# A second pair of PSUM banks, early padding, idle products, and five preparation steps moved from GpSimd to VectorE

### What is the reference?

```python
# recurrence (B=4, H=8, S=768, D=48)
mag = np.sqrt(a_re * a_re + a_im * a_im)
scale = np.minimum(mag, 0.999) / (mag + 1e-06)
for t in range(S):
    S_re, S_im = ar * S_re - ai * S_im + kv, ar * S_im + ai * S_re
    y[:, :, t] = np.einsum('bhd,bhde->bhe', q[:, :, t], S_re)
# dense layer on x = y as (3072, 384)
h = x @ w_in                                   # 384 -> 2048
P = a[0] + a[1] * h + a[2] * h**2 + a[3] * h**3
Q = 1.0 + np.abs(b[0]) * np.abs(h) + np.abs(b[1]) * h**2
x = (P / (Q + 1e-06)) @ w_out                  # 2048 -> 384
# experts: each token goes to the one of the largest logit
expert_idx = np.argmax(xn @ en.T / tau, axis=1)
for e in range(8):
    h = np.maximum(x[mask] @ w1[e], 0.0)       # 384 -> 1024
    out[mask] = gate_w[mask, None] * (h @ w2[e])
```

### What does the change do?

The last unit uses banks 6 and 7 for every other pair of hidden blocks, and the first product waits for the pair before the last one. The padding is written at the start of the last unit from the counts of the first six units, seven tiles for each expert, all by SyncE; the last two scatters come behind it and write over it. The loads of the first rows and the first weights change places. TensorE does 24 small products ahead of the first unit and 16 ahead of the experts, whose results nobody reads. For the first two units the five tensor_tensor steps of the preparation are VectorE's.

```diff
+    NPAD = UNITS * TT + 1
-        H2 = PB[:, 0:2, 0:BLK]
+        def hidden(j, att):
+            n = B_H[0] if att or j % 2 == 0 else B_Y
+            return PB[:, n:n + 2, 0:BLK]
...
-        def pad_rows(eng, half):
-            for e in range(half, E, 2):
-                p = eng.value_load(padi[0:1, e:e + 1], min_val=0, max_val=E * CAP - 128)
-                eng.dma_start(xs[bass.ds(p, 128), :], padrow).then_inc(s_pw, 16)
+        def pad_rows(eng):
+            for e in range(E):
+                p = eng.value_load(padi[0:1, e:e + 1], min_val=0, max_val=E * CAP - NPAD * 128)
+                eng.dma_start(xs[bass.ds(p, NPAD * 128), :].rearrange("(a r) n -> r a n", r=128),
+                              padrow.rearrange("p (o n) -> p o n", o=1).to_broadcast([128, NPAD, ROW])).then_inc(s_pw, 16)
...
# SyncE
-            pad_rows(sp, 0)
+            pad_rows(sp)
...
# GpSimd: prepare() only where ffn is set; ahead of the last unit
+                pool.wait_ge(s_pw, 16 * E)
-            Alongside(prepare(0, 0, ffn=False)).until(NP)
...
# ScalarE
-            act.wait_ge(s_pad, 2)
-            pad_rows(act, 1)
             act.wait_ge(s_pad, 4)
...
             n2 = tile_pairs(act)
-            load_first(0, 0)
-            act.wait_ge(s_sc, 16 * (NTOK // 128))
-            act.wait_ge(s_pw, 16 * E)
+            act.wait_ge(s_pw, 16 * E)
+            act.wait_ge(s_sc, 16 * (NTOK // 128))
             load_rows(0)
+            load_first(0, 0)
...
# VectorE, prepare(); alone is set for units 0 and 1
+                yield spot(1, AFTER_G)
+                if alone:
+                    done(dve, u, "sgn")
+                    V.tensor_tensor(im_sb[:, :, :], im_sb[:, :, :], re_sb[:, :, :], ALU.mult).then_inc(s_pp, 1)
...
+                yield spot(2, AFTER_A)
+                if alone:
+                    done(dve, u, "mag2", "are")
+                    V.tensor_tensor(x[4], x[0], x[4], ALU.add).then_inc(s_pp, 1)
...
+                yield spot(3, AFTER_B)
+                if alone:
+                    done(dve, u, "E", "sim")
+                    V.tensor_tensor(x[4], im_sb[:, :, :], x[4], ALU.mult).then_inc(s_pp, 1)
...
+                yield spot(4, AFTER_G)
+                if alone:
+                    dve.wait_ge(s_qk, (u + 1) * 32)
+                    done(dve, u, "R")
+                    V.tensor_tensor(q_sb[:, :, :], q_sb[:, :, :], x[2], ALU.mult).then_inc(s_pp, 1)
+                    done(dve, u, "iR")
+                    V.tensor_tensor(k_sb[:, :, :], k_sb[:, :, :], x[1], ALU.mult).then_inc(s_pp, 1)
...
# VectorE, last_ffn(), ahead of the last unit (and no longer behind it)
+                dve.wait_ge(s_rd, LEAD + (NU - 2) * NRS)
+                V.tensor_copy(padi[:, :], cnt[:, :]).then_inc(s_pad, 1)
...
# TensorE
-                    pe.wait_ge(s_t3, LEAD + n)
+                    pe.wait_ge(s_t3, LEAD + n - (0 if att or j == 0 else 1))
...
+                    if not ffn and j == 0:
+                        pe.wait_ge(s_bad, u + 1)
+                        keep_busy(24)
...
+            def keep_busy(n):
+                for _ in range(n):
+                    mm(PB[:, B_X2[0], 0:128], ones[:, :], ident[:, :], start=True, stop=True)
...
             pe.wait_ge(s_pad, 4)
+            keep_busy(16)
```

More of the change, by code:

```diff
@@ L496, in _, with prepare @@
             pool.tensor_scalar(efall[:, :, :], eoff[:, :, :], -1.0 / CAP, float(E), ALU.mult, ALU.add).then_inc(s_cst, 1)
-            def prepare(b, h, ffn=True):
+            def prepare(b, h):
                 u = b * UNITS + h
@@ L503, in tt @@
                 def tt(j, o, a, c, op=ALU.mult):
-                    if ffn:
-                        pool.wait_ge(s_q, (u - 2) * NP + j + 1)
+                    pool.wait_ge(s_q, (u - 2) * NP + j + 1)
                     pool.tensor_tensor(o, a, c, op).then_inc(s_pp, 1)
@@ L544, in unit @@
                 nb, nh = (b, 1) if h == 0 else (b + 1, 0)
-                other = Alongside(prepare(nb, nh, ffn) if prep else iter(()))
+                other = Alongside(prepare(nb, nh) if prep and ffn else iter(()))
                 routes = ffn and not (isinstance(u, int) and u == 1)
@@ L699, in back, with front @@
                 f(pair(ms, j), pair(ms, j), ACT.Exp, scale=-1.0).then_inc(s_rq, 1)
-            def front(v, j):
+            def front(v, j, att):
                 n = v * NP + j
+                H2 = hidden(j, att)
                 act.wait_ge(s_h, n + 1)
@@ L727, in unit @@
                     if ffn:
-                        front(u - 1, j)
+                        front(u - 1, j, att)
                     other.until(spot(j + ahead, AFTER_F))
@@ L809, in _ @@
             n2 = tile_pairs(act)
+            act.wait_ge(s_pw, 16 * E)
+            act.wait_ge(s_sc, 16 * (NTOK // 128))
+            load_rows(0)
             load_first(0, 0)
-            act.wait_ge(s_sc, 16 * (NTOK // 128))
-            act.wait_ge(s_pw, 16 * E)
-            load_rows(0)
             act.wait_ge(s_xg, 16)
@@ L846, in prepare @@
                 x = X[h]
+                alone = isinstance(u, int) and u < 2
                 def stt(o, a, y, c, op0, op1=ALU.mult):
@@ L1216, in _ @@
             dve.wait_ge(s_rd, LEAD + NU * NRS)
-            V.tensor_copy(padi[:, :], cnt[:, :]).then_inc(s_pad, 1)
             V.tensor_tensor(pacc[:, :], cnt[:, :], eoff[:, 0, :], ALU.subtract).then_inc(s_pl, 1)
@@ L1350, in scan, with first_product @@
                 recurrence(pe, u, run)
-            def first_product(v, h, j):
+            def first_product(v, h, j, att):
                 n = v * NP + j
+                H2 = hidden(j, att)
                 if not (isinstance(v, int) and v == 0 and j == 0):
-                    pe.wait_ge(s_t3, LEAD + n)
+                    pe.wait_ge(s_t3, LEAD + n - (0 if att or j == 0 else 1))
                 for i in (2 * j, 2 * j + 1):
                     for k in range(KT):
-                        ins = mm(PB[:, B_H[i % 2], 0:BLK], win_sb[:, k, i * 128:(i + 1) * 128], xT[:, h, k, :],
+                        ins = mm(H2[:, i % 2, :], win_sb[:, k, i * 128:(i + 1) * 128], xT[:, h, k, :],
                                  start=(k == 0), stop=(k == KT - 1))
@@ L1412, in unit @@
                     if ffn:
-                        first_product(u - 1, 1 - h, j)
+                        first_product(u - 1, 1 - h, j, att)
                     if att and 2 * j + 1 < STEPS:
```

### What does the profiler show before the change?

How to read it: one execution, slowest core, us unless ns; L and a number is a source line. 1 busy time by engine, 2 the same in 40 slices (tenths; PEclk the granted TensorE clock), 3 DMA queues, 4 the chain that set the end, 5 groups by cost and what they waited for, 6 DMA issues and landing times.

```text
span 1189.2 us, 15625 instructions
## 1 busy us (share of the span) xinstructions
PE 1063.5 (89%) x5234; PEld 771.5 (65%) x5235; DVE 644.0 (54%) x1084; ACT 545.7 (46%) x723; POOL 164.7 (14%) x112
## 2 busy tenths in 40 slices
PE   1557999999999899999999999998279999999997
PEld 1546766666676566666566666544167887788775
DVE  4875399598598499689689635455201111111111
ACT  6442476776686587677687444555100110011000
POOL 3231021011121021022022000000000000000000
PEclk9999899999999899999999999999689999999999
DMA  9755204505405402601700800300377555545554
GB/s 274 225 116 89 73 1 80 101 5 95 102 1 94 108 0 59 141 0 43 157 1 10 198 1 1 127 0 21 118 249 255 178 187 189 187 160 192 187 183 139
DMA packets 62171, 129.22 MB, mean 109 GB/s; under 512 B 4883, under 2 KB 47524, under 8 KB 61344
## 3 DMA queue, kind: packets, MB, share of 16 engines
q1 hardware_dynamic: 37872, 59.09, 21.9%
q10 hardware_dynamic: 20912, 60.00, 15.2%
q0 software_dynamic: 3328, 9.47, 2.1%
HBM read 98.55 MB, written 11.83 MB: 93 GB/s over the span
## 4 chain that ended last, share of the span: by engine, by line
PE 58%; DVE 26%; issue 6%; ACT 5%; DMA 3%; SPq 1%; ACTq 0%; DVEq 0%; POOL 0%; POOLq 0%
PE PB L1359 15%; PE PB L1481 12%; PE PB L1470 12%; PE PB L1372 9%; DVE ST L855 4%; DVE mw L1062 3%; DVE mt L1063 3%; PE PB L1299 3%; PE PB L1314 2%; PE PB L1278 2%; DVE ST L889 2%; DVE ST L849 2%; PE PB L1310 2%; DVE mt L1065 2%; DMA re_sb<-xs 1%
## 5 line engine op out<-in xcount | busy, mean ns | idle before, releaser
L1359 PE MATMUL PB<-xT,win_sb 128*128 128x384 f32 x768 | 276.8, 513 | 15.0 <-DVE mt L1065 14.9
L1372 PE MATMUL PB<-wout_sb,g_sb 128*128 128x392 f32 x768 | 267.0, 497 | 5.1 <-DVE g_sb L1073 5.1
L1359 PEld LDWEIGHTS PB<-xT,win_sb 128*128 128x128 f32 x768 | 148.6, 200 | 113.5 <-DVE mt L1065 19.0
L1372 PEld LDWEIGHTS PB<-wout_sb,g_sb 128*128 128x128 f32 x768 | 143.2, 192 | 101.1 <-DVE g_sb L1073 7.1
L1470 PEld LDWEIGHTS PB<-im_sb,win_sb 128*128 128x128 f32 x1344 | 157.3, 195 | 9.3 <-issue 2.1
L1470 PE MATMUL PB<-im_sb,win_sb 128*128 128x128 f32 x1344 | 157.5, 278 | 1.8 <-issue 1.8
L1481 PE MATMUL PB<-ST,tmp 128*128 x448 | 150.9, 491 | 0.0
L1062 DVE SCALAR_TENSOR_TENSOR mw<-mw,coef,PB 128x768 f32<-128x768 f32 x64 | 64.4, 1006 | 111.7 <-ACT mt L582 111.7
L1481 PEld LDWEIGHTS PB<-ST,tmp 128*128 128x128 f32 x448 | 83.8, 192 | 52.8 <-issue 1.5
L582 ACT ACTIVATE mw<-PB,coef 128x768 f32<-128x768 f32 x64 | 57.6, 899 | 118.5 <-PE PB L1359 118.2
L582 ACT ACTIVATE tmp<-PB 128x512 f32<-128x512 f32 x28 | 16.7, 597 | 206.8 <-PE PB L1470 206.8
(11 more groups left out here) (165 smaller groups left out, 1270.5 us busy)
## 6 DMA issues: line engine op xcount, KB each, us to landing
win_sb<-w ACTq DMA_DIRECT2D x30, 1536.0 KB, 6.4
ST<-tmp SPq DMA_DIRECT2D x48, 193.5 KB, 5.2
ST<-tmp SPq DMA_DIRECT2D x48, 192.0 KB, 7.9
ST<-w ACTq DMA_DIRECT2D x4, 1536.0 KB, 9.4
ST<-w SPq DMA_DIRECT2D x4, 1536.0 KB, 10.8
re_sb<-xs ACTq DMA_DIRECT2D x29, 193.0 KB, 2.6
re_sb<-re_t SPq DMA_DIRECT2D x8, 576.0 KB, 5.3
im_sb<-im_t SPq DMA_DIRECT2D x8, 576.0 KB, 7.0
```

The source lines that it names most:

```text
L1359: ins = mm(PB[:, B_H[i % 2], 0:BLK], win_sb[:, k, i * 128:(i + 1) * 128], xT[:, h, k, :], start=(k == 0), stop=(k == KT - 1))
L1372: ins = mm(PB[:, B_X2[t], 0:DM + E], g_sb[:, i % NG, t * 128:(t + 1) * 128], wout_sb[:, i, :], start=(i == 0), stop=(i == NF - 1))
```

### How long did it take before?

| what | before |
|---|---|
| median of 3 runs | 1192.05 us (1191.1 to 1192.97) |
| the profiled execution, and its span | 1191.01 us, 1189.2 us |
| busy TensorE, VectorE, ScalarE, GpSimd | 89%, 54%, 46%, 14% of the span |
| chain that ended last | PE 58%, DVE 26%, issue 6%, ACT 5%, DMA 3% |
| last dense unit | 758.85 us to 838.2 us |
| the five GpSimd steps of the first unit | 2.62, 3.06, 3.01, 3.12 and 3.26 us |
| a VectorE step of the same size (128 x 1152, two tensors) | 1.36 us |
| two L849 steps, three L889 scans with GpSimd quiet | 2.75 us, 2.82 us |
| twelve L1359 matmuls where nothing held them | 3.87 us |
| 48 expert matmuls (L1470) from the third tile on | 5.36 us |
| second weights loaded into ST from 759.47 us on | two of 1536 KB, 9.5 us to landing |

### What happened to the run time?

The edit saved 1.6% of the run time.

The changed kernel takes 1172.87 us (median of 4 runs, 1169.1 to 1177.43) against 1191.57 us before (4 runs, 1190.54 to 1192.97): a ratio of 0.9844 with a 95% interval of 0.98 to 0.9888, or 13 to 24 us off, 18.7 us by the medians. The profiled execution took 1175.69 us with a span of 1173.9 us, so its stages account for 15.3 us of span; the other 3.4 us lie within the spread of the runs.

A forecast was written before the change was run, and what follows sets the result against it. VectorE with GpSimd beside it bounds the opening, TensorE the last unit, padding and then the row load the handover. 2.5 + 7.3 + 1.5 + 0.5 = 11.8 us off 1192.05, rounded to 1180.5 us, range 1175.5 to 1186 us.

The forecast's parts named there:

- The last unit: Seven pairs of hidden blocks lose TensorE's 0.89 us wait for a bank read and 0.15 us of looser packing: 7.3 us.
- the handover: Before the first expert product: padding goes, rows land some 4 us earlier, weights land near 865 us; gain about 1.5 us.
- the opening: First two units: VectorE's total hardly moves, waits on slower GpSimd go; 1.5 us in the first, 1 us in the second.
- The idle products: Ahead of the experts they save part of the first 48 products' 8.49 us: 0.5 us; before the first unit nothing.
- The forecast's danger: Early padding of 11.1 MB ends near 841 us, holds scatter and last copies, giving about 1195 us; chance of slower 0.04.

### Why was the prediction wrong in size and right in direction?

The main cause of the faster kernel, as the stages show it, is the second pair of PSUM banks in the last unit: with one pair put back alone the kernel took 1180.7 us instead of 1172.9, and its last unit 77.9 us instead of 70.7. Next come the five preparation steps of two units moved to VectorE (1180.4 us with them back on GpSimd, as much by the medians, but 5.6 us at the first dense product), then the handover to the experts (1175.4 us with padding and load order as before, and 3.2 us in the gap ahead of the experts). Forecast were 11.8 us off; the trace shows 15.3 us, the medians 18.7 us, and 1172.87 us lies below the range of 1175.5 to 1186 us, while the one profiled run, 1175.69 us, lies just inside it. The steps that failed are the opening's, 2.5 us forecast and 5.2 us measured, and the handover's, 1.5 us forecast and 3.8 us measured. (The terms add up to 1180.25 us, and the forecast was written as 1180.5 us.)

- **The last unit: the mechanism and the size held.** The forecast took 1.04 us a pair for seven pairs, 7.3 us. Measured was 1.15 us in most pairs (8.97 to 7.82 us), less in the one where routing matmuls had hidden part of the wait, 7.1 us from the first pair's start to the eighth's (62.80 to 55.66 us), and 7.16 us by the kernel with one pair of banks. TensorE has no idle time left between pairs, as forecast: VectorE and ScalarE need 4 to 5 us of the 7.8 us.
- **The opening: half the mechanism was right, and the term was mis-sized.** The forecast had VectorE's total as unchanged, 6.8 us of new work against about 6.9 us of stretching, and gave 1.5 us and 1 us to lost waits on GpSimd. Measured were 2.7 us and 2.5 us. There were no such waits to lose: before the change VectorE waited for ScalarE and TensorE in the opening, never for GpSimd, and no GpSimd step is on the first unit's chain of waits. The gain is the stretching itself. In the first unit a third stretched step was overlooked, the small scaling of the embedding (2.42 us, without GpSimd 0.41 us): with the pairs 5.05 to 2.63 and 7.38 to 2.63 that is 9.2 us given back for 6.8 us of work, 2.4 us net, nearly all of the 2.7 us. In the second unit stretching gave back 2.4 us on nine scans, 2.1 us on the step that updates the state and 1.8 us on a scaling (2.53 to 0.75), 6.3 us in all. Of its 6.7 us of new steps 2.5 us fell into idle time of VectorE: two waits ahead of its mask steps shrank from 4.72 to 3.48 us and from 1.81 to 0.54 us. So 2.1 us of the 2.5 us are accounted for.
- **The handover: mis-sized again.** The forecast let the rows land 4 us earlier and the first weights end the handover near 865 us, 1.5 us of gain. Measured was 3.8 us; the rows landed 6.9 us earlier, counted from the last step of the plan, the list of tiles for the experts. It was right that the weights end it now, but they were issued 3.7 us behind the plan's last step and not 4.6 us, landed 7.1 us later, and the products began as they landed, with the transposes already done: about 0.9 us less to issue, 0.9 us less to land and 0.5 us less behind it than the forecast had. With padding and order as before the gap from the plan to the first expert product was 14.1 us instead of 10.9, with only the order as before 11.5 us.
- **The last product's clock: not in the forecast.** Its twelve matmuls took 4.22 us at the full clock instead of 5.73 us at a mean of 0.73, behind the same 2.74 us of idle time. It is not an effect of the second pair of banks: with one pair they took 4.23 us. And it is at least in part luck: with only the first weights loaded ahead of the rows, which comes behind this product, they took 5.84 us, and in the other five variants 4.2 us. The kernel before has one trace alone, so whether it always runs them at the lower clock stays open.
- **The idle products: as forecast next to nothing.** Without them the kernel took 1174.4 us, within the interval. In the opening the clock had risen and fallen again before the first unit's products. Ahead of the experts the forecast of 0.5 us did not show: the experts took 322.07 us after 322.15 us before.
- **Given back in the middle: 2.4 us, not in the forecast.** Between the first dense product and the last unit the changed kernel took 631.0 us instead of 628.6. The chain of waits has the largest part in one place, at the first lap of the loop over the batches, where the profile names nothing that holds ScalarE. First the kernel before, then the changed one:

```profile
398.69 3.87 issue
```

```profile
392.14 7.41 issue
```

  It read 5.8 to 7.5 us in all six variants too, those included that differ in the opening, the banks or the loads, so none of these parts alone makes it. The stall ended 10.0 and 10.2 us after the next unit's loads were issued (at 392.53 us before, 389.38 us after; 9.3 to 11.6 us in the variants), but began 6.2 us behind them before the change and 2.8 us after it, so what differs is how much of the loads' time it meets. What shifts it stays open, and so does the stage: it took 628.4 to 632.0 us in the six variants and did not follow the stall (629.9 us with a stall of 7.5 us, 628.4 us with 5.8 us).
- **The forecast's danger, the padding holding the scatter, did not come.** It assumed the pace of the small padding of before, 1.5 MB in 10 us. The large padding, with the second weights beside it, ran at 358 GB/s and was through 18 us ahead of the next scatter. The 10 us before were 4.4 us to issue its eight transfers, split over two queues, and 5.8 us for the last to land.

The 3.4 us between the profiled difference and that of the medians is not tied to a stage. The changed kernel's runs spread over 8 us (1169.1 to 1177.43), the first four of before over 2.4 us and the seven measured beside the first experiments over 7.3 us (1185.65 to 1192.96), and only one run of each was profiled. The expert stage alone, which the change hardly touches, took 321.0 to 325.6 us in the eight traces.

### What carries over to other kernels?

When a step moves off GpSimd, add up every VectorE step over SBUF data that lay over it, the small ones too: here most of them took twice as long or more, and that came to more than the moved work cost. Steps that read PSUM kept their length over GpSimd steps here (0.95 us with and without). Where TensorE waits about a microsecond in every round for the reader of one accumulator, look for banks that the last phase has left free: a second pair took the whole wait. Work that needs only an upper bound can be written early and written over later, if a compute-bound stretch with free DMA time is there to hide it. Of two loads on one queue, let the small one that starts a chain go first; here that was worth about 0.6 to 1.0 us.

### What did the runs show of the hardware that was not expected?

- A 14.2 MB burst, most of it rows of 1544 bytes, ran at 358 GB/s for 40 us beside a TensorE that was busy without a gap. Its 11.1 MB of padding slowed the unit by nothing that can be seen (70.72 us with them, 70.73 us without).
- Until its first change the granted clock reads 1.00, whatever it is: before the change the first unit's window shows 1.00, in the changed kernel 0.50, and the same sixteen matmuls take 3.65 us in both (1.72 us in later units of the kernel before).
- Of two engines that met on SBUF, either could be the one held up: VectorE's scans took 7.38 us over GpSimd steps in the first unit, and in the second three scans took their usual 2.82 us while the GpSimd step took 5.62 us. A VectorE step that read PSUM (0.66 us, a mask over 128 x 512) kept its length over the same GpSimd step.
- The twelve matmuls of the last dense product, behind the same 2.74 us of idle time, ran at the full clock in six traces of the changed kernel and its variants, and in a seventh not (4.22 and 5.84 us). The Trainium skill, page "TensorE: Matmul & The Clock Gate", part 1, says that the number of matmuls at the low clock at a kernel's start varies from run to run; these rows show such variation at a kernel's middle.
- The stall at the loop's first lap varied from 3.87 to 7.5 us, with the DMA engines busy for 0.65 to 0.93 of that time. The Trainium skill, page "Runtime: NRT & Kernel Launch", section "Instruction fetch mechanics", says that a taken branch to code out of its window has to fetch that code by DMA first. The traces agree: in each of the eight, three to five packets of DMA queues of the kind "instruction", 8 or 16 KB each, start during the stall, three of them in its last 2.8 us. That the unit's loads hold them up is argued from the times, and no run tests it.
